# Linear attention and two expert layers on one core: where the attention outputs of odd chunks are made, and who takes them out of PSUM

## The chip, the core and the metric

The kernel runs on one core of a Trainium2 chip. The metric is the device time of one execution in microseconds, and the median of several runs is quoted. Engines run their own instruction streams and wait for each other through semaphores: TensorE (PE; its weight loads are listed as PEld), VectorE (DVE), ScalarE (ACT), GpSimd (POOL) and SyncE (SP), which issues the DMAs here.

## What is computed

The reference is a recurrent attention with a decaying state, per batch (4) and head (8), over 768 tokens of 48 numbers:

```
for t in range(S):
    y[t] = r[t] @ (state + (u*k[t]) v[t]^T)
    state = w[t][:, None] * state + k[t] v[t]^T
```

All y, laid out as 3072 tokens x 384, go through two layers: h = x @ w_in, g = h * clip(h+3, 0, 6) / 6, x = g @ w_out (inner width 2048), and then (x @ w_a * x @ w_b) @ w_out (inner width 1536). Everything is float32.

## The kernel before

**Attention** is cut into eight *steps* s (a batch and half of its tokens each), and a step into two *units* x = 0, 1. A unit has two pairs of heads with 384 tokens each. On the partitions a head of a pair has half of the 128 (`head(h)`, 48 rows from 0 or from 64). Tokens are taken in *chunks* of 64; chunks come in twos, an even one (g = 0, partitions 0 to 63 when tokens lie on the partitions, `half(0)`) and an odd one (g = 1, partitions 64 to 127). Each unit owns two PSUM banks, `att_ps[x][:, 0, :]` and `att_ps[x][:, 1, :]`.

Of a step's work, this matters here:
- `first` and `level` (L330, L345) make scores inside the chunks; VectorE takes them into `A` (`take_first`, `take_scores`) and scales the r and k columns in place (`raise_level`).
- `updates` (L372) makes the chunks' state updates, and `sum_states` on VectorE (L517) runs through them one after another, so that each chunk has the state in front of it.
- `outputs(s, x)` (L385) makes y. Its first loop (L391) is the own part: 24 products v^T A, contracted over the 64 tokens of half g, into bank g, partitions of head h. Its second loop (L403) adds what the state in front of the chunk gives: for each of the chunks m (10 in even steps, 12 in odd ones, where the carried state comes in) and both heads a product contracted over the rows of head h, into bank m % 2, partitions of head h. Between the two loops stands a wait of PE for its own first loop (`s_local`).
- `take_y(s, x)` on ScalarE (L628) copies y from PSUM to `X`, in two instructions of 128 x 384 per unit, the last of the four into `Y3`, from which six DMAs (`pack`, L245) move the fourth pair into the gaps of `X`.

A float32 product is two MATMUL and two LDWEIGHTS instructions in the trace: the 24 of the first loop are 48, the 20 or 24 of the second 40 or 48.

**The layers** go in tiles n of 128 inner columns over a block of tokens (384 tokens in the first block, then mostly 512). `hidden(n)` (L410) makes h with 9 products, `hidden_read` (ScalarE), `gate` (VectorE), `gate_hi` (ScalarE) and `gate_lo` (VectorE) turn it into a gated tile in two parts, and `project(n)` (L437) adds it to the outputs with 9 products. While attention runs there is one bank for h: `hidden(n)` waits until `gate(n-1)` is done.

**The order** is written out by hand in all engines over places (s, i), i = 0 to 7 (`places`, L215), one tile n = 8(s-1) + i - 1 at each place. PE at place i: an attention part, `hidden(n)`, sometimes another attention part, `project(n-1)`. Place 0 has `first` of both units, places 1 to 5 the levels, 6 the updates. At place 7:

```
                    else:
                        outputs(s, 0)
                if n is not None:
                    hidden(n)
...
                    if i == 7:
                        outputs(s, 1)
                if n:
                    project(n - 1)
```

`first(s + 1, x)` then waits until y of the unit is taken (L335) and until ScalarE has made its inputs (`bonus`, L599). ScalarE's order at place 7 is `gate_hi(n-1)`, `bonus(s+1, 0)`, `take_y(s, 0)`, `bonus(s+1, 1)`, `hidden_read(n)`, `take_y(s, 1)` (L701 to L718). VectorE's is `gate_lo(n-1)`, `gate(n)`; at place 6 it is `gate_lo`, `sum_states(s, 0)`, `gate`, `sum_states(s, 1)`; at place 0 `gate_lo`, then `take_first` and `raise_level` of each unit, `gate`. The tokens of a new block are split in two parts by `split_hi` (ScalarE, L647), which waits for the step's `pack`, and `split_lo` (VectorE, L536); block 0 is split at place (1, 0), blocks 1, 2, 3 at (3, 0), (5, 0), (7, 0), each just before `hidden` needs it.

After step 7 the tiles go on alone, from about 417 us of the 1062 on.

Of the kernel before, what the change touches and what calls it, by code (L numbers as in the profile page):

```python
# [55 lines left out]
def build(nc, rkw_d, v_d, u_d, mask_d, first_d, ident_d, w1_d, w2_d, out_d):  # L56
# [5 lines left out]
    with top:  # L62
# [64 lines left out]
        s_up = [sem(f"level_raised{x}") for x in range(2)]  # L127
        s_sum = [sem(f"state_summed{x}") for x in range(2)]
        s_local = sem("own_chunk_done")
        s_yev = sem("y_taken")  # L130
        s_pack = sem("y_packed")
        s_slice = [sem(f"slice_loaded{n}") for n in range(NF1 + NF2)]
        s_whi, s_wlo = sem("weights_hi"), sem("weights_lo")
# [81 lines left out]
        def places():  # L215

            for s in range(NSTEP + 1):
                for i in range(NPLACE if s < NSTEP else 1):
                    n = NPLACE * (s - 1) + i - 1
                    yield s, i, n if n >= 0 else None  # L220

        block = top.enter_context(nc.Block())

        @block.sync
        def _(sp):
            def load_rk(s, x):
                at, i = place_of(s, x), (2 * s + x) % 4
                sp.dma_start(cols(slice(0, P), at, 2 * S), rkw_d[s, x, :, 0:2 * S]).then_inc(s_rk[i], 16)

            def load_w(s, x):  # L230
                at, i = place_of(s, x) + 2 * S, (2 * s + x) % 4
                sp.dma_start(cols(slice(0, P), at, S), rkw_d[s, x, :, 2 * S:3 * S]).then_inc(s_w[i], 16)

            def load_v(s, x):

                at, i = place_of(s, x) + 2 * S, (2 * s + x) % 4
                sp.wait_ge(s_up[x], NL * s + 1)
                sp.wait_ge(s_t[x], s + 1)
                sp.dma_start(cols(slice(0, P), at, S), v_d[s, x]).then_inc(s_v[i], 16)

            def load_slice(n):
                src = w1_d[n] if n < NF1 else w2_d[n - NF1]
                sp.dma_start(slice_raw(n), src).then_inc(s_slice[n], 16)

            def pack(s):  # L245
                sp.wait_ge(s_yev, 4 * (s + 1))
                for i in range(KT):
                    for half in range(2):
                        dst = X[64 * half + 48:64 * half + 64, i, s * SEG:(s + 1) * SEG]
                        src = Y3[64 * half + 16 * i:64 * half + 16 * i + 16, :]  # L250
                        sp.dma_start(dst, src).then_inc(s_pack, 16)

            load_rk(0, 0)
            sp.dma_start(u_sb[:], u_d).then_inc(s_u, 16)
            sp.dma_start(first_mask[:], first_d).then_inc(s_first, 16)
            load_rk(0, 1)
            load_w(0, 0)
            sp.dma_start(mask[:], mask_d).then_inc(s_mask, 16)
            load_w(0, 1)
            sp.dma_start(ident[:], ident_d).then_inc(s_ident, 16)  # L260
            for x in range(2):
                load_v(0, x)
            for x in range(2):
                load_rk(1, x)
                load_w(1, x)
            for n in range(NF1):
                sp.wait_ge(s_slot[1], 2 + n // 2 if n < 14 else 8)
                load_slice(n)
            for s in range(1, NSTEP + 1):
                pack(s - 1)  # L270
                for x in range(2):
                    if s + 1 < NSTEP:
                        sp.wait_ge(s_slot[x], NSLOT * s)
                        load_rk(s + 1, x)
                        load_w(s + 1, x)
                for x in range(2):
                    if s < NSTEP:
                        load_v(s, x)

            for n in range(NF1, NF1 + NF2):  # L280
                m = n - NF1 - NLATE
                if m < 0:
                    sp.wait_ge(s_pack, 16 * 6 * NSTEP)
                else:
                    sp.wait_ge(s_o, N1 - NF1 + w1_tiles_below(m))
                load_slice(n)

            for t in range(NB2):
                for k in range(KT):
                    sp.wait_ge(s_ev, KT * (NB1 + t) + k + 1)  # L290
                    sp.dma_start(out_d[:, k, t * TB:(t + 1) * TB], X[:, k, t * TB:(t + 1) * TB]).then_inc(s_out, 16)
            sp.wait_ge(s_out, 16 * KT * NB2)
# [36 lines left out]
        def _(pe):  # L329
            def first(s, x):  # L330

                r_at, k_at, e_at = place_of(s, x), decay_at(x), EVEN_R + x
                pe.wait_ge(s_bonus[x], 3 * (s + 1))
                if s:
                    pe.wait_ge(s_yev, 4 * (s - 1) + 2 * (x + 1))  # L335
                for c in range(NT):
                    for h in range(2):
                        for g in range(2):
                            at = c * P + g * C
                            queries = AP(rkwd, HP * h * WID + r_at + at + 1, [[WID, D], [e_at - r_at - 1, 2], [2, HALF]])  # L340
                            last = nc.tensor.matmul(att_ps[x][half(g), h, c * C:(c + 1) * C],  # L341
                                                    cols(head(h), k_at + at, C), queries, start=True, stop=True)
                last.then_inc(s_slot[x], 1)
# [38 lines left out]
                                                    start=True, stop=True)  # L382
                last.then_inc(s_slot[x], 1)

            def outputs(s, x):  # L385
                r_at = place_of(s, x)
                pe.wait_ge(s_sum[x], sums_before(s + 1))
                for c in range(NT):
                    for g in range(2):
                        for h in range(2):  # L390
                            last = nc.tensor.matmul(att_ps[x][head(h), g, c * C:(c + 1) * C],  # L391
                                                    cols(half(g), r_at + 2 * S + c * P + HP * h, D),
                                                    A[x][half(g), h, c, :],
                                                    start=(c == 0), stop=False, skip_group_check=True)
                last.then_inc(s_local, 1)
                pe.wait_ge(s_local, 2 * s + x + 1)
                for m in (2, 1, 4, 3, 8, 5, 10, 7, 0, 9, 6, 11):
                    a, n = divmod(m, NCS)
                    if n == 0 and s % 2 == 0:
                        continue  # L400
                    for h in range(2):
                        state = carry[x][head(h), a, :] if n == 0 else cols(head(h), r_at + S + m * D, D)
                        last = nc.tensor.matmul(att_ps[x][head(h), m % 2, m // 2 * C:(m // 2 + 1) * C],  # L403
                                                state, cols(head(h), r_at + m * C, C),
                                                start=False, stop=True, skip_group_check=True)
                last.then_inc(s_slot[x], 1)
# [3 lines left out]
            def hidden(n):  # L410
# [12 lines left out]
                elif n > NMIX + 3:  # L423
                    pe.wait_ge(s_g, n - 3)
                elif n > NMIX:
                    pe.wait_ge(s_yev, 4 * NSTEP)
                elif n:
                    pe.wait_ge(s_g, n)
                for half, i in enumerate(hidden_banks(n)):
# [22 lines left out]
            for s, i, n in places():  # L452
                if s < NSTEP:
# [6 lines left out]
                    elif i == 6:  # L460
                        for x in range(2):
                            updates(s, x)
                    else:
                        outputs(s, 0)
                if n is not None:
                    hidden(n)
                if s < NSTEP:
# [1 line left out]
                        for x in range(2):  # L469
                            turn_keys(s, x)  # L470
                    if i == 7:
                        outputs(s, 1)
                if n:
                    project(n - 1)
            for n in range(NMIX, N1):
# [10 lines left out]
        def _(dve):  # L486
# [30 lines left out]
            def sum_states(s, x):  # L517
# [4 lines left out]
                for n in range(1, NCS + 1 - s % 2):  # L522
                    for a in range(2):
# [9 lines left out]
                                                           op0=ALU.mult, op1=ALU.add).then_inc(s_sum[x], 1)  # L533
                        done += 1

            def split_lo(t):  # L536
                XB, at, w = XS[x_buffer(t)], STARTS[t], BLOCKS[t]
                for k in range(KT):
# [24 lines left out]
            for s, i, n in places():  # L563
# [17 lines left out]
                    gate(n)  # L581
                if s < NSTEP and i == 6:
                    sum_states(s, 1)
                if s == 1 and i == 0:
                    split_lo(0)
                for t in range(1, NB1):
# [11 lines left out]
        def _(act):  # L598
# [28 lines left out]

            def take_y(s, x):  # L628
                act.wait_ge(s_slot[x], NSLOT * (s + 1))
                for a in range(2):  # L630
                    j = 2 * x + a
                    if j == NPAIR - 1:
                        if s:
                            act.wait_ge(s_pack, 16 * 6 * s)
                        dst = Y3[:]
                    else:
                        dst = X[:, j, s * SEG:(s + 1) * SEG]
                    src = AP(att_ps[x], a * NT // 2 * C, [[1024, P], [C, NT // 2], [512, 2], [1, C]])
                    act.wait_ge(s_yev, 4 * s + j)
                    nc.scalar.activation(dst.rearrange("p (c g t) -> p c g t", c=NT // 2, g=2), src,  # L640
                                         ACT.Copy).then_inc(s_yev, 1)

            def fill_hi(n):
                act.wait_ge(s_slice[n], 16)
# [53 lines left out]
            for s, i, n in places():  # L698
# [6 lines left out]
                        take_top(s, x)  # L705
                if s < NSTEP and i == 7:
                    if s + 1 < NSTEP:
                        bonus(s + 1, 0)
                    take_y(s, 0)
                    if s + 1 < NSTEP:  # L710
                        bonus(s + 1, 1)
                if n is not None:
                    hidden_read(n)
                if s < NSTEP and i == TOP:
                    for x in range(2):
                        take_turned(s, x)
                if s < NSTEP and i == 7:
                    take_y(s, 1)  # L718
                if s == 0 and i > 5 or s == 1 and i < 6:
                    j = NPLACE * s + i - 6  # L720
                    fill_hi(2 * j)
# [75 lines left out]
```

## Time and profile before

| | |
|---|---|
| median of 3 runs | 1067.81 us (1065.94 to 1068.16) |
| the profiled execution | 1063.87 us |
| its span, first to last instruction | 1062.1 us, mean granted clock 0.987 |
| PE busy | 1022.5 us (96%) |
| DVE, ACT, POOL busy | 453.4, 349.5, 125.2 us |
| L391 (own part), PE busy | 15.5 us, 768 instructions |
| L403 (states in front), PE busy | 24.0 us + 4.0 us, 704 instructions |
| L640 (y out of PSUM), ACT busy | 11.8 + 3.9 us, 32 instructions |

Times below are microseconds from the start of the span. A row of the timeline is a run of equal instructions: its start, how long it took from the first start to the last end, engine, line, operation, output and inputs, shape, count, and in brackets the idle time before it and what ended it. PE's rows overlap a little, since the next products start while the last ones drain; so the distance from one row's start to the next is what a row costs.

### The profile page before, as it was taken

How to read it: one execution, taken by the hardware profiler on the slowest of the kernel's cores; microseconds unless marked ns; L12 is line 12 of the kernel's file. 1: busy time of each engine (PE TensorE's matmuls, PEld its weight loads, DVE VectorE, ACT ScalarE, POOL GpSimd, SP SyncE). 2: the span in 40 equal slices, each digit the busy share in tenths (PEclk: the TensorE clock that was granted, in tenths of full speed). 3: DMA queues.
4: the chain of work that ended last, by engine and by line, in shares of the span. 5: the costliest groups of instructions: out<-in, count | busy, mean ns of one | idle time of the engine just before them, and what ended most of it. 6: DMA issues, size and time to landing. Idle time of an engine off the chain costs nothing.

```text
span 1062.1 us, 25784 instructions
## 1 busy us (share of the span) xinstructions
PE 1022.5 (96%) x11576; PEld 872.4 (82%) x11576; DVE 453.4 (43%) x761; ACT 349.5 (33%) x603; POOL 125.2 (12%) x129
## 2 busy tenths in 40 slices
PE   5699899999999999999999999999999999999998
PEld 5688888787878777899999988888888888888886
DVE  6495867575747573434434423223222222232221
ACT  1445153434342433433435432212212221221222
POOL 2272620202010200200001530000000000000000
PEclk9979899999999999999999999999999999999999
DMA  6631211111112000000002300000000000000000
GB/s 216 244 121 47 83 55 74 61 69 67 63 33 97 23 17 22 31 1 1 2 1 89 130 5 1 4 27 1 30 1 1 30 0 1 30 1 1 30 1 30
DMA packets 15756, 46.21 MB, mean 44 GB/s; under 512 B 2720, under 2 KB 3616, under 8 KB 15648
## 3 DMA queue, kind: packets, MB, share of 16 engines
q1 hardware_dynamic: 15648, 44.58, 11.7%
q8 instruction: 91, 1.49, 0.6%
q14 instruction: 17, 0.14, 0.0%
HBM read 38.67 MB, written 4.72 MB: 41 GB/s over the span
## 4 chain that ended last, share of the span: by engine, by line
PE 92%; DVE 4%; issue 2%; ACT 1%; DMA 0%; ACTq 0%; DVEq 0%
PE h_ps L432 47%; PE acc_ps L447 33%; PE att_ps L355 5%; DVE rkwd L515 2%; PE att_ps L403 2%; PE att_ps L391 1%; PE att_ps L367 1%; PE att_ps L380 1%; PE att_ps L341 1%; DVE A L489 1%; DVE A L501 1%; DMA rkwd<-rkw_in 0%; ACT G L685 0%; DVE G L556 0%; DVE act L548 0%
## 5 line engine op out<-in xcount | busy, mean ns | idle before, releaser
L432 PE MATMUL h_ps<-XS,W_rest 128*128 128x512 f32 x1080 | 258.3, 392 | 0.0
L432 PEld LDWEIGHTS h_ps<-XS,W_rest 128*128 128x128 f32 x1080 | 202.8, 188 | 45.8
L432 PE MATMUL h_ps<-XS,W 128*128 128x384 f32 (+1 forms) x1008 | 231.2, 375 | 5.4 <-issue 4.9
L447 PE MATMUL acc_ps<-G,W 128*128 128x384 f32 (+1 forms) x1008 | 222.5, 365 | 0.0
L556 DVE TENSOR_TENSOR G<-act,G 128x512 fp32r<-128x512 f32 (+1 forms) x184 | 125.3, 681 | 193.2 <-ACT G L685 193.2
L432 PEld LDWEIGHTS h_ps<-XS,W 128*128 128x128 f32 x1008 | 183.8, 193 | 24.7 <-issue 5.7
L447 PEld LDWEIGHTS acc_ps<-G,W 128*128 128x128 f32 x1008 | 183.8, 190 | 19.8
L685 ACT ACTIVATE G<-act 128x512 fp32r<-128x512 f32 (+1 forms) x184 | 109.4, 595 | 195.4 <-PE acc_ps L447 108.6
L551 DVE TENSOR_TENSOR act<-act,h_ps 128x512 f32<-128x512 f32 x72 | 49.5, 688 | 288.7 <-ACT act L674 288.7
L674 ACT ACTIVATE act<-h_ps 128x512 f32<-128x512 f32 x72 | 43.0, 597 | 284.6 <-PE h_ps L432 284.6
L447 PE MATMUL acc_ps<-G,W_rest 128*128 128x512 f32 x540 | 134.1, 393 | 0.8 <-DVE G L556 0.8
L672 ACT ACTIVATE act<-h_ps,three 128x384 f32<-128x384 f32 (+1 forms) x112 | 70.1, 626 | 166.7 <-PE h_ps L432 166.7
L447 PEld LDWEIGHTS acc_ps<-G,W_rest 128*128 128x128 f32 x540 | 101.3, 188 | 24.0 <-ACT G L685 1.2
L548 DVE SCALAR_TENSOR_TENSOR act<-act,h_ps 128x384 f32<-128x384 f32 (+1 forms) x112 | 68.2, 609 | 95.2 <-ACT act L672 95.2
L515 DVE TENSOR_TENSOR rkwd<-rkwd 128x768 f32<-128x768 f32 x96 | 103.0, 1080 | 0.8 <-PE att_ps L355 0.8
L355 PEld LDWEIGHTS att_ps<-rkwd 48*64 48x64 f32 x3840 | 70.2, 150 | 28.7 <-issue 20.5
L355 PE MATMUL att_ps<-rkwd 48*64 48x32 f32 x3840 | 75.9, 233 | 15.2 <-DVE rkwd L515 12.6
L311 POOL TENSOR_TENSOR rkwd<-rkwd 128x384 f32<-128x384 f32 (+2 forms) x96 | 56.9, 596 | 259.6 <-PE att_ps L341 246.1
L432 PE MATMUL h_ps<-XS,W_first 128*128 128x512 f32 x216 | 51.6, 392 | 0.0
L432 PEld LDWEIGHTS h_ps<-XS,W_first 128*128 128x128 f32 x216 | 40.5, 188 | 9.0
L317 POOL TENSOR_TENSOR W_rest<-W_rest_raw,W_rest 128x1152 fp32r<-128x1152 f32 x10 | 27.0, 2706 | 158.5 <-ACT W_rest L645 158.5
L501 DVE COPY_PREDICATED A<-mask,att_ps 128x384 f32<-128x384 int32 x64 | 43.5, 679 | 3.8 <-PE att_ps L355 3.8
(40 smaller groups left out, 472.8 us busy)
## 6 DMA issues: line engine op xcount, KB each, us to landing
rkwd<-rkw_in SPq DMA_DIRECT2D x16, 768.0 KB, 6.2
rkwd<-rkw_in SPq DMA_DIRECT2D x16, 384.0 KB, 6.8
rkwd<-v_in SPq DMA_DIRECT2D x16, 384.0 KB, 5.9
W_raw<-w_in SPq DMA_DIRECT2D x16, 384.0 KB, 6.1
W_rest_raw<-w_in SPq DMA_DIRECT2D x10, 576.0 KB, 3.6
out<-X SPq DMA_DIRECT2D x18, 256.0 KB, 2.2
X<-Y SPq DMA_DIRECT2D x48, 24.0 KB, 1.9
W_first_raw<-w_in SPq DMA_DIRECT2D x2, 576.0 KB, 4.2
```

Of the source, the lines that this page charges most:

```text
L311: ins = nc.gpsimd.tensor_tensor(dst, AP(rkwd, at, [[WID, P], [2, n]]), AP(rkwd, at + 1, [[WID, P], [2, n]]), ALU.mult)
L355: last = nc.tensor.matmul(att_ps[x][half(g), h, c * n:(c + 1) * n], cols(head(h), S + at, C), queries, start=True, stop=True)
L432: last = nc.tensor.matmul(h_ps[i][:, 0:w], weights(second, f, wp, half * DM + k * P), XS[x_buffer(t)][:, xp, k, 0:w], start=(p == 0 and k ...
L447: last = nc.tensor.matmul(acc_ps[:, k, 0:w], weights(second, f, wp, at + k * P), G[buffer(n)][:, gp, 0:w], start=(f == 0 and p == 0), stop ...
L501: nc.vector.copy_predicated(out, mk, dt).then_inc(s_taken[x], 1)
L515: nc.vector.tensor_tensor(qk, qk, tt, ALU.mult).then_inc(s_up[x], 1)
L548: nc.vector.scalar_tensor_tensor(a, a, 6.0, h_ps[hidden_banks(n)[0]][:, 0:w], op0=ALU.min, op1=ALU.mult).then_inc(s_g, 1)
L551: nc.vector.tensor_tensor(a, a, h_ps[hidden_banks(n)[1]][:, 0:w], ALU.mult).then_inc(s_g, 1)
L556: nc.vector.tensor_tensor(g[:, 1, 0:w], act_sb[buffer(n)][:, 0:w], g[:, 0, 0:w].bitcast(fp32), ALU.subtract).then_inc(s_glo, 1)
L672: nc.scalar.activation(a, bank, ACT.Relu, bias=three[:, 0:1]).then_inc(s_r, 1)
L674: nc.scalar.activation(a, bank, ACT.Copy).then_inc(s_r, 1)
L685: nc.scalar.activation(G[buffer(n)][:, 0, 0:w], act_sb[buffer(n)][:, 0:w], ACT.Copy).then_inc(s_ghi, 1)
```

## The change

The outputs of odd chunks are made in the partitions of the other head of the pair: in the own part head h of half g goes to `head((h + g) % 2)`, in the part of the states in front to `head((h + m) % 2)`. `outputs` is cut in two, `own_chunks` and `chunks_in_front`. At place 7 PE no longer has `outputs(s, 0)` ahead of `hidden(n)`; behind `hidden(n)` come the own chunks of both units and then the states in front of both.

y is taken by two engines. ScalarE takes the even chunks (bank 0, all 128 partitions): one instruction of 384 columns for unit 0, two of 192 for unit 1. VectorE takes the odd chunks (bank 1) with the halves crossed back: for each piece two copies of 64 partitions, two of 384 columns for unit 0 and four of 192 for unit 1. ScalarE's order at place 7 becomes `gate_hi(n-1)`, `bonus` of both units, `hidden_read(n)`, `take_y` of both units; VectorE's `gate_lo(n-1)`, `gate(n)`, `take_odd_y` of both units. The one semaphore of y becomes two, for which `pack`, `first` and the first tile behind the attention wait.

```
-                if s:
-                    pe.wait_ge(s_yev, 4 * (s - 1) + 2 * (x + 1))
+                if s:
+                    pe.wait_ge(s_yeven, 3 * (s - 1) + 1 + 2 * x)
+                    pe.wait_ge(s_yodd, 6 * (s - 1) + 2 + 4 * x)
...
-            def outputs(s, x):
-                r_at = place_of(s, x)
+            def own_chunks(s, x):
+                v_at = place_of(s, x) + 2 * S
                 pe.wait_ge(s_sum[x], sums_before(s + 1))
...
-                            last = nc.tensor.matmul(att_ps[x][head(h), g, c * C:(c + 1) * C],
+                            last = nc.tensor.matmul(att_ps[x][head((h + g) % 2), g, c * C:(c + 1) * C],
...
+            def chunks_in_front(s, x):
+                r_at = place_of(s, x)
+                pe.wait_ge(s_sum[x], sums_before(s + 1))
                 pe.wait_ge(s_local, 2 * s + x + 1)
                 for m in (2, 1, 4, 3, 8, 5, 10, 7, 0, 9, 6, 11):
...
-                        last = nc.tensor.matmul(att_ps[x][head(h), m % 2, m // 2 * C:(m // 2 + 1) * C],
+                        last = nc.tensor.matmul(att_ps[x][head((h + m) % 2), m % 2, m // 2 * C:(m // 2 + 1) * C],
...
-                    else:
-                        outputs(s, 0)
                 if n is not None:
                     hidden(n)
...
                     if i == 7:
-                        outputs(s, 1)
+                        for x in range(2):
+                            own_chunks(s, x)
+                        for x in range(2):
+                            chunks_in_front(s, x)
...
+            def take_odd_y(s, x):
+                dve.wait_ge(s_slot[x], NSLOT * (s + 1))
+                for to, pairs in y_places(s, x):
+                    if to is Y3 and s:
+                        dve.wait_ge(s_pack, 16 * 6 * s)
+                    for h in range(2):
+                        nc.vector.tensor_copy(y_out(to, s, x, half(h), 1), y_in(x, half(1 - h), 1, pairs)).then_inc(s_yodd, 1)
...
-                for a in range(2):
...
+                for to, pairs in y_places(s, x):
+                    if to is Y3 and s:
+                        act.wait_ge(s_pack, 16 * 6 * s)
+                    nc.scalar.activation(y_out(to, s, x, slice(0, P), 0), y_in(x, slice(0, P), 0, pairs),
+                                         ACT.Copy).then_inc(s_yeven, 1)
```

## Rows read from the trace of the kernel before

**Rows 1.** The page: busy times, and TensorE's granted clock in 40 slices of 26.6 us.

```profile
PE 1022.5 (96%) x11576; PEld 872.4 (82%) x11576; DVE 453.4 (43%) x761; ACT 349.5 (33%) x603; POOL 125.2 (12%) x129
...
PEclk9979899999999999999999999999999999999999
```

**Rows 2.** The page: the chain that ended last, by engine.

```profile
PE 92%; DVE 4%; issue 2%; ACT 1%; DMA 0%; ACTq 0%; DVEq 0%
```

**Rows 3.** Timeline of PE, step 2 (even), places 6 to 8, blocks of 384.

```profile
140.75 1.73 PE L447 MATMUL acc_ps<-G,W 128*128 128x384 f32 x9
142.41 0.89 PE L391 MATMUL att_ps<-A,rkwd 64*48 64x64 f32 x48
143.38 1.32 PE L403 MATMUL att_ps<-rkwd 48*48 48x64 f32 x40
144.63 1.84 PE L432 MATMUL h_ps<-XS,W 128*128 128x384 f32 x9
...
148.63 1.85 PE L447 MATMUL acc_ps<-G,W 128*128 128x384 f32 x9
150.41 1.64 PE L341 MATMUL att_ps<-rkwd 48*64 48x64 f32 x96
```

**Rows 4.** Timeline of PE, step 3 (odd), places 6 and 7, blocks of 512.

```profile
192.18 2.26 PE L447 MATMUL acc_ps<-G,W 128*128 128x512 f32 x9
194.38 0.89 PE L391 MATMUL att_ps<-A,rkwd 64*48 64x64 f32 x48
...
201.56 2.38 PE L447 MATMUL acc_ps<-G,W 128*128 128x512 f32 x9
```

**Rows 5.** Line L403: duration ns min/median/max; what PE's queue waited for.

```profile
L403 PE MATMUL att_ps<-rkwd x640: 216/216/338, 41.6 to 416.2; 48*48 48x64 f32 x160
...
  PE att_ps L391: 3.9, 16
```

**Rows 6.** Timeline of DVE, step 2, places 6 to 8.

```profile
141.57 0.55 DVE L548 SCALAR_TENSOR_TENSOR act<-act,h_ps 128x384 f32<-128x384 f32 x1 [0.43 <-ACT act L672]
142.04 0.32 DVE L528 COPY rkwd<-att_ps 128x48 f32<-128x48 f32 x2
...
143.68 0.43 DVE L532 SCALAR_TENSOR_TENSOR carry<-rkwd,att_ps 128x48 f32<-128x48 f32 x2
144.03 0.55 DVE L556 TENSOR_TENSOR G<-act,G 128x384 fp32r<-128x384 f32 x1
...
151.14 0.56 DVE L556 TENSOR_TENSOR G<-act,G 128x384 fp32r<-128x384 f32 x1 [2.80 <-ACT G L685]
...
157.30 2.10 DVE L540 TENSOR_TENSOR XS<-X,XS 128x512 fp32r<-128x512 f32 x3
```

**Rows 7.** Timeline of ACT, step 2, places 7 and 8.

```profile
143.00 1.16 ACT L609 ACTIVATE rkwd<-rkwd,u_sb 128x384 f32<-128x384 f32 x2
144.06 0.55 ACT L610 ACTIVATE rkwd<-rkwd 128x384 f32<-128x384 f32 x1
...
149.33 0.49 ACT L640 ACTIVATE Y<-att_ps 128x384 f32<-128x384 f32 x1
150.58 0.53 ACT L685 ACTIVATE G<-act 128x384 fp32r<-128x384 f32 x1 [0.76 <-PE acc_ps L447]
...
155.72 1.67 ACT L659 ACTIVATE XS<-X 128x512 fp32r<-128x512 f32 x3 [1.26 <-DMA X<-Y]
```

**Rows 8.** Groups by shape: reads of PSUM by DVE and ACT (mean ns behind the bar).

```profile
L489 DVE COPY_PREDICATED A<-first_mask,att_ps 128x768 f32<-128x768 int32 x16 | 30.4, 1901 | 14.4 <-PE att_ps L341 14.4
...
L640 ACT ACTIVATE X<-att_ps 128x384 f32<-128x384 f32 x24 | 11.8, 491 | 15.7 <-PE att_ps L403 15.2
```

**Rows 9.** Timeline of PE, the places where PE waits around a step's end.

```profile
48.55 1.07 PE L341 MATMUL att_ps<-rkwd 48*64 48x64 f32 x56 [1.50 <-issue]
...
159.49 2.33 PE L432 MATMUL h_ps<-XS,W 128*128 128x512 f32 x9 [1.54 <-issue]
```

**Rows 10.** Timeline of PE, the same nine products at the lower clock.

```profile
126.32 3.00 PE L432 MATMUL h_ps<-XS,W 128*128 128x384 f32 x9
```

More of the change, by code:

```diff
@@ L129, in build @@
         s_local = sem("own_chunk_done")
-        s_yev = sem("y_taken")
+        s_yeven, s_yodd = sem("even_y_taken"), sem("odd_y_taken")
         s_pack = sem("y_packed")
@@ L220, in places, with y_places, y_out, y_in @@
                     yield s, i, n if n >= 0 else None
+        def y_places(s, x):
+            return ((X, (0, 1)),) if x == 0 else ((X, (0,)), (Y3, (1,)))
+        def y_out(to, s, x, rows, g):
+            if to is Y3:
+                return Y3[rows, :].rearrange("p (c g t) -> p g c t", g=2, t=C)[:, g]
+            out = X[rows, 2 * x:2 * x + 2 - x, s * SEG:(s + 1) * SEG].rearrange("p a (c g t) -> p g a c t", g=2, t=C)[:, g]
+            return out if x == 0 else out[:, 0]
+        def y_in(x, rows, g, pairs):
+            n = NT // 2
+            src = att_ps[x][rows, g, pairs[0] * n * C:(pairs[-1] + 1) * n * C]
+            return src.rearrange("p (a c t) -> p a c t", c=n, t=C) if len(pairs) == 2 else src.rearrange("p (c t) -> p c t", t=C)
         block = top.enter_context(nc.Block())
@@ L245, in pack @@
             def pack(s):
-                sp.wait_ge(s_yev, 4 * (s + 1))
+                sp.wait_ge(s_yeven, 3 * (s + 1))
+                sp.wait_ge(s_yodd, 6 * (s + 1))
                 for i in range(KT):
@@ L390, in outputs @@
                         for h in range(2):
-                            last = nc.tensor.matmul(att_ps[x][head(h), g, c * C:(c + 1) * C],
-                                                    cols(half(g), r_at + 2 * S + c * P + HP * h, D),
+                            last = nc.tensor.matmul(att_ps[x][head((h + g) % 2), g, c * C:(c + 1) * C],
+                                                    cols(half(g), v_at + c * P + HP * h, D),
                                                     A[x][half(g), h, c, :],
@@ L425, in hidden @@
                 elif n > NMIX:
-                    pe.wait_ge(s_yev, 4 * NSTEP)
+                    pe.wait_ge(s_yeven, 3 * NSTEP)
+                    pe.wait_ge(s_yodd, 6 * NSTEP)
                 elif n:
@@ L583, in _ @@
                     sum_states(s, 1)
+                if s < NSTEP and i == 7:
+                    for x in range(2):
+                        take_odd_y(s, x)
                 if s == 1 and i == 0:
@@ L629, in take_y @@
                 act.wait_ge(s_slot[x], NSLOT * (s + 1))
-                for a in range(2):
-                    j = 2 * x + a
-                    if j == NPAIR - 1:
-                        if s:
[L634 to L641, printed above, removed]
+                for to, pairs in y_places(s, x):
[3 more added lines that the diff above has]
+                                         ACT.Copy).then_inc(s_yeven, 1)
             def fill_hi(n):
@@ L707, in _ @@
                     if s + 1 < NSTEP:
[L708 to L711, printed above, removed]
+                        for x in range(2):
+                            bonus(s + 1, x)
                 if n is not None:
@@ L717, in _ @@
                 if s < NSTEP and i == 7:
-                    take_y(s, 1)
+                    for x in range(2):
+                        take_y(s, x)
                 if s == 0 and i > 5 or s == 1 and i < 6:
```

## The prediction

> **What bounds the kernel now.** The page comes first: TensorE is busy for 96% of the span, the other engines for less than half [rows 1]. That average mixes two stages, so the next view is the chain that ended last: 92% of it is PE's own work, 4% VectorE's [rows 2]. So a microsecond of PE's time at a place where PE waits for nobody is a microsecond of the result. The change touches place 7 of each step, so the timeline of PE there decides [rows 3, 4]. It shows no idle bracket in step 2 or in step 3: outputs, `hidden`, outputs, `project` follow each other directly, and what the outputs cost is read as the distance from start to start. DVE and ACT at the same place [rows 6, 7] have to be read for who could become late once PE is faster.
>
> **How fast the small products go.** In L391 48 instructions take 0.89 us [rows 3]; one lasts 0.216 us [the same median for L403 in rows 5], so 47 follow in 0.67 us, 14.3 ns apart. In L403 40 take 1.32 us: 39 in 1.10 us, 28.3 ns apart. Operand widths are nearly the same, so width doesn't explain the factor of two. The code does: L391 uses four combinations of contracted half and output half, L403 only two (half 0 to half 0, 1 to 1). Each combination, a quarter of the array, starts an instruction every 57 ns in both loops (4 x 14.3, 2 x 28.3). I take the quarter as the unit that is busy. With the halves crossed, even chunks of L403 use two quarters and odd chunks the other two, and its order alternates even and odd chunks.
>
> **PE, place 7, steps 1 to 7.**
> - Own part: the four quarters are still used evenly, only in another order. 96 instructions in 24 rounds of 56 ns: 1.34 us for both units, as before.
> - States in front: in odd steps 48 instructions per unit on four quarters are 12 rounds, for both units 24 rounds = 1.34 us (before: 48 rounds, 2.69 us). In even steps chunks 0 and 6 are left out, so the quarters of odd chunks carry six chunks and the others four. The fuller ones decide: again 24 rounds, 1.34 us (before: 40 rounds, 2.24 us). Gain 1.34 us in odd, 0.90 us in even steps.
> - The wait for the own part: L391 to L403 is 0.97 us from start to start [rows 3], 0.30 us more than its 12 rounds; PE's queue lists this wait 16 times, 3.9 us [rows 5]. Behind the change the own part of unit 1 (0.67 us) stands between unit 0's own part and its use, and unit 0's states in front (0.67 us) do the same for unit 1. Both cover 0.30 us. Gain 0.60 us a step.
> - Going from small products to large ones costs 0.13 us (L403 to L432: 1.25 us less 20 rounds of 56 ns), the way back some 0.1 us where nine large ones stand alone: L447 at 148.63 to L341 is 1.78 us, the same nine at 140.75 take 1.66 us [rows 3]. `hidden(n)` now follows `project(n-2)` directly, so one of each goes: about 0.24 us.
>
> In whole sums: before, from the first L391 to the last `project` 6.22 us in step 2 [rows 3], 7.18 us in step 3 [rows 4]; less the bare `hidden` (1.66 and, by the 512 row ahead, 2.20 us) 4.56 and 4.98 us. After: 48 rounds + 0.13 = 2.82 us. Gains 1.74 (even) and 2.16 us (odd); 3 x 1.74 + 4 x 2.16 = **13.9 us**.
>
> **Is anything late at the new times?** Step 2, blocks of 384, is the tightest:
> - `hidden(n)` moves to 142.41 and needs `gate(n-1)`: done at 141.57 + 0.55 = 142.12 [rows 6]. Cover 0.3 us; in blocks of 512 more.
> - The own part starts at 142.41 + 1.66 = 144.07, unit 1's at 144.74. `sum_states(s, 1)` ends at 143.68 + 0.43 = 144.11 [rows 6]. No wait.
> - Then `project` at 146.89 and `first` at 148.67 instead of 150.41. Unit 0's y is complete at about 146.3, unit 1's at 147.0.
> - ACT: `bonus` takes 1.61 us per unit [rows 7]; both from 143.00 on end at 146.2. `hidden_read` stands behind both instead of one, and so does `gate(n)` on DVE, at about 146.8 to 147.4; it is wanted by `hidden(n+1)` only after `first`. Even chunks then cost ACT 0.49 us [rows 8] and twice some 0.3 us: done at 148.0, ahead of `first`.
> - DVE: no row has a plain copy of 384 columns from PSUM. L548 reads PSUM at this size with 0.47 us to the next start, two L528 copies of 48 columns take 0.32 us together [rows 6]. From these 0.47 us for 384 and an estimated 0.29 us for 192: 2 x 0.47 + 4 x 0.29 = 2.1 us, from 147.3 to 149.4. Bounds: not under 1.0 us (six times L528's 0.16); above, by L489 with 1.90 us for 768 columns [rows 8], 0.95 and 0.5 us, in sum 3.9 us. I take 2.1, the nearest in kind.
> - `first(s+1, 0)` at 148.67 finds its y taken (148.3). `first(s+1, 1)`, 0.75 us later, needs the last copy at 149.4: 0.1 us late in steps 1 and 2. Blocks of 512 give half a microsecond more.
> - Behind the copies DVE has `gate_lo`, the first two masks and `raise_level`, which the levels wait for. Today `gate_lo` waits 2.80 us for ACT [rows 6], which waits for `project` [rows 7]; this gap takes the copies. `project` will end at 148.74, `gate_lo` could start at 149.4: just when DVE is free. What covers the copies is this gap, and nothing of it is left in steps 1 and 2.
> - SP: `pack` waits for all of y, and the loads of the next step queue behind its six DMAs. y ends at 149.4 instead of 149.82 [rows 7], 0.4 us earlier, while PE wants the new block 1.74 us earlier. In step 2 this matters: ACT waited 1.26 us for these DMAs at 155.72, DVE's split began at 157.30 [rows 6, 7], PE's at 159.49 after 1.54 us of idleness [rows 9]. With ACT at 155.3 its first third is done at about 155.9, when DVE would come at 155.56: 0.3 us lost. Blocks 2 and 3 need packs of an earlier step; for them the chain through DVE alone counts, and it moves with PE. Loads and inputs of the next step aren't needed for most of a step.
>
> The extra semaphores add a wait to `first`, `pack` and the first lone tile; those are met by the same moment and cost nothing of their own. Small losses: 0.1 + 0.1 + 0.3 = 0.5 us.
>
> **Step 0** has no tiles, so little of the above holds: PE waits there for DVE's sums, and at 48.55 for 1.50 us with no releaser named [rows 9]. y would be complete and packed about half a microsecond earlier. I take a gain of 0.4 us, bounds -1.0 (a lower clock or the same idleness a little longer) and 1.5 (that idleness gone).
>
> **Sum:** 13.9 + 0.4 - 0.5 = 13.8 us. The profiled execution (1063.87 us) would become 1050.1 us. It lies 3.9 us under the median of the runs, 1067.81 us, against which I predict: **1054.0 us**.
>
> **Rivals.**
> - *A, no widening.* Row 0-63 and row 64-127 products of one chunk write the same bank at once; what sets 28.3 ns could be that, and not the quarter. Then L403 stays at its rounds, and only the wait and the transitions go: 0.84 us x 7 - 0.1 = 5.8 us, 1062.0 us. Against it: L403 already alternates banks from chunk to chunk, so a limit by bank would let two chunks run side by side, and they don't. The Trainium skill ("TensorEngine Tiling (Array Packing)", Gotcha 1: PSUM Pressure) speaks for A: it says that different row tiles cannot use one PSUM bank simultaneously; by that rule the time would be A's. The trace of before can't refute it outright, its rates favour the quarter. Chance 0.11.
> - *B, VectorE's copies become the wait.* At the upper bound (3.9 us) `first` and the mask chain are late by 1.8 us in steps 1 and 2 and by some 1.2 us in steps 3 to 6: 8.4 us lost, 1062.4 us; between, all times from 1056 on. For it: the cover is used up exactly; against: L548 costs half of that bound. Chance 0.12.
> - *C, slower by the same queue.* It decides once the copies hold DVE for over 4.6 us a step (2.1 + 0.5 of slack + 2.0 of gain). If each of the six, wide or narrow, cost 0.95 us, it were 5.7 us: 2 x 3.6 + 4 x 3.1 = 19.6 us lost, 1073.6 us. Nothing in rows 6 points there. Chance 0.04.
> - *D, nothing comes through*: what PE saves reappears in the waits for DVE in the levels or in the splits (within 0.2%, about what a measurement of this kernel can tell from no change). Around the outputs PE's timeline is unbroken [rows 3, 4], so 0.03.
>
> **The numbers.** The forecast has 0.70: 1054.0 us. Below: step 0 at its better bound (-1.1), and fewer falls of the clock. Slices 3 and 5 show them [rows 1]; the nine products took 3.00 instead of 1.84 us at the lower clock [rows 3, 10], and where gaps shift, two or three such stretches can go (or come), 1.2 us each for nine products alone. That makes 1048.5. Above: the same the other way, and most of B: 1061.0. A, C and D stay out (0.18). Faster 0.70 + 0.11 + 0.12 - 0.01 = 0.92, same 0.04, slower 0.04.
>
> **What the profile after would show.** Right: L403's instructions 14 ns apart, in 1.5 us for 80 to 96 of both units; no wait of L403 for L391; place 7 from the start of `hidden` to that of `project` at about 4.5 us (384) and 5.0 us (512); VectorE's six copies in 2.1 us, with `gate_lo` close behind; `first` without a bracket from step 3 on. Wrong: L403 still at 28 ns (A); `first` or the masks with brackets that name the new copies (B, C); the 1.54 us ahead of block 1's first `hidden` growing by as much as place 7 lost (D); or `hidden` at place 7 waiting for `gate`, whose cover of 0.3 us I count as enough.

## The result, and the profile after

The changed kernel takes 1054.19 us (median of 5 runs, 1052.89 to 1055.10); the kernel before, on the same chip, 1065.94 us (5 runs). The ratio is 0.989, with a 95% interval of 0.9871 to 0.9908: faster by 11.8 us. On a second chip (e0 below) it was 0.9923 (0.9907 to 0.9939). The forecast was 1054.0 us, with 13.8 us of gain. The profiled execution took 1054.89 us, its span 1053.1 us, 9.0 us less than that of before.

The page after, busy times and granted clock, beside [rows 1]:

```profile
PE 1010.6 (96%) x11576; PEld 864.3 (82%) x11576; DVE 474.3 (45%) x809; ACT 342.2 (32%) x595; POOL 126.0 (12%) x129
...
PEclk9999899999999999999999999999999999999999
```

PE does the same number of instructions in 11.9 us less busy time; DVE has 48 instructions and 20.9 us more, its six copies in each of eight steps among them.

The timeline of PE in step 2, places 6 to 8, beside [rows 3] (L455 is `hidden`, L470 `project`, L409 the own chunks, L425 the states in front, L358 `first`):

```profile
139.19 1.73 PE L470 MATMUL acc_ps<-G,W 128*128 128x384 f32 x9
140.75 1.75 PE L455 MATMUL h_ps<-XS,W 128*128 128x384 f32 x9
142.43 1.56 PE L409 MATMUL att_ps<-A,rkwd 64*48 64x64 f32 x96
143.81 1.52 PE L425 MATMUL att_ps<-rkwd 48*48 48x64 f32 x80
145.26 1.85 PE L470 MATMUL acc_ps<-G,W 128*128 128x384 f32 x9
147.04 0.94 PE L358 MATMUL att_ps<-rkwd 48*64 48x64 f32 x48
148.50 0.93 PE L358 MATMUL att_ps<-rkwd 48*64 48x64 f32 x48 [0.52 <-DVE Y L566]
...
156.97 4.18 PE L455 MATMUL h_ps<-XS,W 128*128 128x512 f32 x9 [1.32 <-issue]
```

The 80 instructions of L425 start within 1.52 - 0.22 = 1.30 us, 16.5 ns apart on average (before: 28.3), and they follow L409 without a bracket. In step 3, an odd one, the 96 start between 198.11 and 199.42 us, 13.8 ns apart. From `hidden` to `project` it is 145.26 - 140.75 = 4.51 us; about 4.5 was forecast. So place 7 in step 2 is as predicted to 0.03 us. Two things are not: `first` of unit 1 waits 0.52 us for VectorE's last copy (0.1 was counted), and the `hidden` at 156.97, which had a wait already before, now runs at the lower granted clock (4.18 us against 2.33 in [rows 9]).

The same place in step 4:

```profile
247.20 1.56 PE L409 MATMUL att_ps<-A,rkwd 64*48 64x64 f32 x96
248.58 1.19 PE L425 MATMUL att_ps<-rkwd 48*48 48x64 f32 x64
250.71 0.55 PE L425 MATMUL att_ps<-rkwd 48*48 48x64 f32 x16 [0.94 <-issue]
251.19 2.37 PE L470 MATMUL acc_ps<-G,W 128*128 128x512 f32 x9
```

After 64 of 80 instructions PE stands still for 0.94 us; "issue" says that the profile shows nothing it waited for. No program wait stands there. The same happens in steps 1 (1.38 us, at 96.33) and 7 (1.32 us, at 406.92) and in no other: 3.64 us that no step of the prediction had.

DVE in step 2, beside [rows 6] (L566 is the copy of odd chunks, L588 `gate_lo`):

```profile
145.07 0.56 DVE L580 SCALAR_TENSOR_TENSOR act<-act,h_ps 128x384 f32<-128x384 f32 x1 [2.06 <-ACT act L700]
145.66 1.92 DVE L566 COPY X<-att_ps 64x384 f32<-64x384 f32 x4
147.61 0.74 DVE L566 COPY Y<-att_ps 64x192 f32<-64x192 f32 x2
148.39 1.00 DVE L588 TENSOR_TENSOR G<-act,G 128x384 fp32r<-128x384 f32 x1
```

The copies last from 145.66 to 148.35, 2.69 us instead of the estimated 2.1; `gate_lo` follows at once. The gap that was to cover them is used up, and 0.6 us more.

**Place by place** (start of `hidden` after, less that of before, from the two timelines):

```
hidden at place        (1,1)   (2,0)   (3,0)   (4,0)   (5,0)   (6,0)   (7,0)   (8,0)
after less before, us  +0.42   -0.12   -2.62   -1.94   -2.61   -6.38   -8.17   -9.00
```

Steps 3, 5 and 6 can be read between places of equal clock: step 3 takes -1.94 - 0.26 = -2.20 us (its early places stood at +0.26), step 5 -6.44 + 4.16 = -2.28, step 6 -8.29 + 6.44 = -1.85; forecast -2.16, -2.16 and -1.74. Steps 1, 4 and 7 bring 0.5 to 0.7 us each instead of 2.16, 1.74 and 2.16: their idle stretch (1.38, 0.94 and 1.32 us) is most of what is missing. Step 0 loses 0.42 us. Steps 2 to 5 also gain and lose by the lower clock: before, it lay from 112.99 to 116.4, from 126.64 to 130.06 and from 266.59 to 270.0, after from 111.87 to 118.7 and from 156.25 to 163.07.

### The profile page after: what moved, and what is told of

Same layout as the page of the kernel before. It is cut to its first block, busy times and chain, and to the rows that moved or that the text cites. A ratio compares the mean times of both kernels' runs of the same rounds, so it can differ in the third digit from the quotient of the medians.

```text
span 1053.1 us, 25828 instructions
## 1 busy us (share of the span) xinstructions
PE 1010.6 (96%) x11576; PEld 864.3 (82%) x11576; DVE 474.3 (45%) x809; ACT 342.2 (32%) x595; POOL 126.0 (12%) x129
## 3 DMA queue, kind: packets, MB, share of 16 engines
q8 instruction: 92, 1.51, 0.6%
## 4 chain that ended last, share of the span: by engine, by line
PE 89%; DVE 6%; issue 3%; ACT 1%; DMA 0%; ACTq 0%; DVEq 0%
PE h_ps L455 47%; PE acc_ps L470 32%; PE att_ps L372 5%; DVE rkwd L539 3%; PE att_ps L384 1%; PE att_ps L425 1%; PE att_ps L397 1%; PE att_ps L409 1%; PE att_ps L358 1%; DVE A L525 1%; DVE A L513 1%; DMA rkwd<-rkw_in 0%; ACT G L713 0%; ACT rkwd L644 0%; DVE act L580 0%
## 5 line engine op out<-in xcount | busy, mean ns | idle before, releaser
L455 PE MATMUL h_ps<-XS,W_rest 128*128 128x512 f32 x1080 | 258.3, 392 | 0.0
L455 PEld LDWEIGHTS h_ps<-XS,W_rest 128*128 128x128 f32 x1080 | 202.8, 188 | 45.8
L455 PE MATMUL h_ps<-XS,W 128*128 128x384 f32 (+1 forms) x1008 | 229.5, 373 | 5.1 <-issue 4.7
L470 PE MATMUL acc_ps<-G,W 128*128 128x384 f32 (+1 forms) x1008 | 223.3, 366 | 0.0
L455 PEld LDWEIGHTS h_ps<-XS,W 128*128 128x128 f32 x1008 | 183.0, 192 | 24.8 <-issue 5.5
L588 DVE TENSOR_TENSOR G<-act,G 128x512 fp32r<-128x512 f32 (+1 forms) x184 | 125.8, 684 | 171.5 <-ACT G L713 171.5
L470 PEld LDWEIGHTS acc_ps<-G,W 128*128 128x128 f32 x1008 | 184.6, 191 | 19.6
L470 PE MATMUL acc_ps<-G,W_rest 128*128 128x512 f32 x540 | 134.1, 393 | 0.8 <-DVE G L588 0.8
L470 PEld LDWEIGHTS acc_ps<-G,W_rest 128*128 128x128 f32 x540 | 101.3, 188 | 24.0 <-ACT G L713 1.2
L455 PE MATMUL h_ps<-XS,W_first 128*128 128x512 f32 x216 | 51.6, 392 | 0.0
L455 PEld LDWEIGHTS h_ps<-XS,W_first 128*128 128x128 f32 x216 | 40.5, 188 | 9.0
L333 POOL TENSOR_TENSOR W_rest<-W_rest_raw,W_rest 128x1152 fp32r<-128x1152 f32 x10 | 27.1, 2707 | 158.5 <-ACT W_rest L673 158.5
```

The costliest lines, as they stand in the source:

```text
L455: last = nc.tensor.matmul(h_ps[i][:, 0:w], weights(second, f, wp, half * DM + k * P), XS[x_buffer(t)][:, xp, k, 0:w], start=(p == 0 and k ...
L470: last = nc.tensor.matmul(acc_ps[:, k, 0:w], weights(second, f, wp, at + k * P), G[buffer(n)][:, gp, 0:w], start=(f == 0 and p == 0), stop ...
L588: nc.vector.tensor_tensor(g[:, 1, 0:w], act_sb[buffer(n)][:, 0:w], g[:, 0, 0:w].bitcast(fp32), ALU.subtract).then_inc(s_glo, 1)
```

## The experiments

Two readings are tried: that the quarters, and not the new order, make L425 faster, and that the idle stretches are PE waiting for its next instructions. For the second the trace has a count. With all of PE's instructions in order of start (MATMUL, LDWEIGHTS and semaphore instructions), the first product behind the idle stretch is

```
after, step 1:  number  4035 = 15 x 256 + 195
after, step 4:  number 10691 = 41 x 256 + 195
after, step 7:  number 17347 = 67 x 256 + 195
```

and the stretches with "issue" in step 0, before and after, come at 194 or 195 above a multiple of 256 too. The page's part on DMA queues has the carrier:

```profile
q8 instruction: 92, 1.51, 0.6%
```

92 packets for 1.51 MB are 16.4 KB each. 92 x 256 = 23,552 is just over the 23,526 instructions that the trace has of PE, so a packet is 256 of them.

The trace also has the time of each packet. The 15th, 41st and 67th are the only packets of any queue that start between the own chunks and `project` of steps 1, 4 and 7. They were in at 95.04, 249.20 and 405.67 us, and PE went on at 96.33, 250.70 and 406.92, which is 1.29, 1.50 and 1.25 us later. In all nine traces no block begins sooner than 1.18 us after its packet is in (counted from 194 above a multiple of 256, the k-th packet for the k-th multiple). So the stretches are a wait for instructions; what fills the 1.2 to 1.5 us behind the packet is not shown.

From one block's beginning to the next, PE took 3.43, 3.05 and 3.33 us in the three steps with a stretch, while the small products behind each other use 256 up in about 1.8 us (128 MATMUL and 128 LDWEIGHTS, 14 ns a pair). The Trainium skill ("Runtime: NRT & Kernel Launch", Instruction fetch mechanics) says that an engine's instructions come in blocks of 16 KiB, 256 instructions, by a DMA queue of its own while the current block is executed, and that crossing a boundary is mostly hidden. The block size agrees with the 16.4 KB here; the hiding holds for this loop in the kernel before, where at most 96 small MATMULs (192 instructions) run without nine large ones between them, and not after, where 176 or 192 do (352 or 384 instructions).

**e1: the halves not crossed.** All else stays as changed: order, the split in two functions, two engines.

```
-  matmul(att_ps[x][head((h + g) % 2), g, ...
+  matmul(att_ps[x][head(h), g, ...
-  matmul(att_ps[x][head((h + m) % 2), m % 2, ...
+  matmul(att_ps[x][head(h), m % 2, ...
-  tensor_copy(y_out(to, s, x, half(h), 1), y_in(x, half(1 - h), 1, pairs))
+  tensor_copy(y_out(to, s, x, half(h), 1), y_in(x, half(h), 1, pairs))
```

> The changed kernel with the halves not crossed: outputs of odd chunks stay in their own head's half, the order and the two evicting engines stay as changed. Theory of the quarters (each combination of contracted half and output half is busy for 56 ns per instruction): the states in front fall back to two quarters and 28 ns per instruction, 2.24 us (even steps) and 2.69 us (odd) for both units instead of 1.34 us, so 3 x 0.90 + 4 x 1.34 = 8.1 us more in steps 1 to 7; the three idle stretches without a releaser in this loop (1.38, 0.94, 1.32 us in the changed kernel) go or shrink, because instructions are used up more slowly. In sum 1058 to 1062 us. Rival (the new order and the two units in one slot made the loop faster, not the quarters): 14 ns stay and the time stays at 1054 us.

Measured: 1063.66 us (10 runs; before on that chip 1065.21, ratio 0.9991, 0.9971 to 1.0012). PE in step 2, with the stretch in L425 over all steps (times counted for both parts of PE) below it:

```profile
146.66 1.56 PE L409 MATMUL att_ps<-A,rkwd 64*48 64x64 f32 x96
148.03 2.42 PE L425 MATMUL att_ps<-rkwd 48*48 48x64 f32 x80
```

```profile
  issue: 1.4, 4
```

L425 takes 2.42 us instead of 1.52: 0.90 us more, to the hundredth what the theory says for an even step. The stretches shrink to 0.29 us in step 1 and 0.24 us in step 4, as 28 ns a product leave more time for a fetch, and none is left in step 7. The order alone is not the reason of the faster loop, and the bank isn't either: the two kernels write the same banks in the same order. What the order gives by itself shows from the `project` ahead of place 7 to the one in it: in step 6 that is 8.94 us before, 8.01 in e1 and 7.11 in the changed kernel, in step 3 it is 9.38, 8.46 and 7.12. So the order is worth 0.92 to 0.93 us (forecast 0.84), and the crossing another 0.90 us in an even and 1.34 us in an odd step, as forecast.

The time is above the expected range, and by itself it shows no gain over the kernel before. In the profiled run step 1 began 6 us late, by a lengthening of step 0 that the last section shows; the runs scatter over 6 us, and whether the others had it is not recorded.

**e2: the halves crossed, in the old order.**

```
+                    else:
+                        own_chunks(s, 0)
+                        chunks_in_front(s, 0)
                 if n is not None:
                     hidden(n)
...
-                        for x in range(2):
-                            own_chunks(s, x)
-                        for x in range(2):
-                            chunks_in_front(s, x)
+                        own_chunks(s, 1)
+                        chunks_in_front(s, 1)
```

ScalarE's and VectorE's takes of unit 0 go back ahead of `hidden_read(n)` and `gate(n)`.

> The halves crossed and taken by two engines, but in the old order of place 7: own part and states in front of unit 0, hidden, the same of unit 1, project. Theory: the loop of states in front runs at 14 ns; the wait for the own part (0.30 us, twice a step) and two changes between small and large products (0.24 us) come back, 0.84 x 7 = 5.9 us more; and the three idle stretches (3.6 us in all) go, because no more than 192 small instructions follow each other without nine large products between, if these stretches are PE waiting for its next 256 instructions. 1056 to 1057 us. Rival on the idle stretches (they belong to the loop itself, a wait or the writes of four quarters into two banks): they stay in unit 1's loop, and the time is 1060 us.

Measured: 1057.59 us (7 runs), ratio 0.9934 (0.9913 to 0.9955); 0.6 us above the expected range. PE in step 4, and who let L425 wait:

```profile
246.92 0.89 PE L409 MATMUL att_ps<-A,rkwd 64*48 64x64 f32 x48
247.98 0.89 PE L425 MATMUL att_ps<-rkwd 48*48 48x64 f32 x40 [0.18 <-PE att_ps L409]
248.80 2.36 PE L455 MATMUL h_ps<-XS,W 128*128 128x512 f32 x9
251.09 0.89 PE L409 MATMUL att_ps<-A,rkwd 64*48 64x64 f32 x48
252.16 0.89 PE L425 MATMUL att_ps<-rkwd 48*48 48x64 f32 x40 [0.18 <-PE att_ps L409]
```

40 instructions start in 0.67 us, 17 ns apart: the crossing works in the old order too. No stretch above 0.18 us is left in L425, in any step, so the rival on the stretches falls. What returns is the wait for the own part, twice a step. It costs more than I had read off: L409 to L425 is 1.06 us, 0.39 more than 12 rounds. From the `project` ahead of place 7 to the one in it, step 6 takes 8.25 us, against 7.11 in the changed kernel: 1.14 us a step instead of 0.84.

**e3: 128 instructions more in step 0.** 32 float32 products (`SHIFT` is 8) into a bank that is written anew before anyone reads it.

```
                         for x in range(2):
                             turn_keys(s, x)
+                        if s == 0:
+                            k_at = place_of(0, 0) + S
+                            for c in range(SHIFT):
+                                for h in range(2):
+                                    for g in range(2):
+                                        nc.tensor.matmul(acc_ps[half(g), h, 0:D], cols(head(h), k_at + g * C, C),
+                                                         ident[head(h), 0:D], start=True, stop=True)
```

> The changed kernel with 32 products more in step 0 (64 MATMUL and 64 LDWEIGHTS, 128 instructions, into a PSUM bank that nobody reads before it is written anew). In the changed kernel all three idle stretches of the loop of states in front come at the same count of PE's instructions: 195 above a multiple of 256. Theory (PE waits for the next 256 instructions, which take about 3 us to fetch from the moment the last ones begin, while the small products use 256 up in 1.8 us): the stretches stay at 195 above a multiple of 256, so they leave steps 1, 4 and 7 and come up in step 3 and less in step 6 or 5, 0.3 to 1.4 us each. The time is 1052 to 1056 us. Rival (they belong to a place of the program: unit 1's loop in steps 1, 4 and 7): they stay there, at 67 above a multiple of 256.

Measured: 1058.21 us (8 runs), ratio 0.9937 (0.9916 to 0.9958); above the expected range, with step 1 late by 8 us in the profile (last section). The stretches in the loop (L426 here) are now one of 1.54 us in step 3, one of 0.29 us in step 1 and one of 0.76 us in step 0, at 48.20, and none in steps 4 and 7:

```profile
206.37 0.31 PE L426 MATMUL att_ps<-rkwd 48*48 48x64 f32 x3 [1.54 <-issue]
```

All three stand at 194 or 195 above a multiple of 256 again, and end 1.36 to 1.59 us after their packet is in. A place of the program would have kept its stretch; the count took it along. That is what the theory says, though the one in step 0 and the rest in step 1 were not foreseen, and nothing came up in steps 5 and 6.

**e0: the changed kernel again,** beside the next three on one chip.

> The changed kernel as it is, beside the next three, so that they can be compared on one chip. 1053 to 1057 us, with the idle stretches in the loop of states in front again at 195 above a multiple of 256 of PE's instructions, in steps 1, 4 and 7, 3 to 4 us in all. If they depended on chance (memory traffic), they would come in other steps.

Measured: 1056.53 us (6 runs; before there 1064.74), ratio 0.9923 (0.9907 to 0.9939). The stretches came in steps 1, 4 and 7 again, 1.18, 1.21 and 1.05 us, at the same numbers (195): not chance. PE went on 1.30, 1.21 and 1.53 us after the packet.

**e5: unit 0's own chunks ahead of hidden(n).**

```
+                    else:
+                        own_chunks(s, 0)
                 if n is not None:
                     hidden(n)
...
-                        for x in range(2):
-                            own_chunks(s, x)
+                        own_chunks(s, 1)
                         for x in range(2):
                             chunks_in_front(s, x)
```

> The changed kernel, but the own chunks of unit 0 stand ahead of hidden(n) again, so that no more than 288 small instructions of the outputs follow each other instead of 384. Theory (fetching of instructions): the idle stretches go or fall under 0.3 us each, 3.6 us less, and two more changes between small and large products a step cost 0.24 to 0.36 us, 1.7 to 2.5 us in all: 1 to 2 us less than the changed kernel. Rival (the stretches belong to the loop): they stay and the time is 2 us longer.

Measured: 1053.16 us (4 runs, 1053.02 to 1054.14), 3.4 us less than e0; ratio to before 0.9891 (0.9872 to 0.9910). PE in step 4:

```profile
242.68 0.89 PE L409 MATMUL att_ps<-A,rkwd 64*48 64x64 f32 x48
243.50 2.37 PE L455 MATMUL h_ps<-XS,W 128*128 128x512 f32 x9
245.79 0.89 PE L409 MATMUL att_ps<-A,rkwd 64*48 64x64 f32 x48
246.50 1.52 PE L425 MATMUL att_ps<-rkwd 48*48 48x64 f32 x80
247.95 2.37 PE L470 MATMUL acc_ps<-G,W 128*128 128x512 f32 x9
```

No stretch is left in L425. Breaking the row of small products costs 0.35 us a step: from the `project` ahead of place 7 to the one in it, steps 3, 5 and 6 take 7.47 us, against 7.12 in e0 (step 2: 6.40 against 6.10). In seven steps that is some 2.3 us, and the stretches took 3.4 us in e0. That explains 1.1 us of the 3.4 gained; the rest is not traced. It lies between runs whose granted clocks fall at different places, and e0's own runs span 4 us.

**e4: ScalarE takes all of unit 0.**

```
+                    for h in range(2) if x == 0 else ():
+                        nc.scalar.activation(y_out(to, s, x, half(h), 1), y_in(x, half(1 - h), 1, pairs),
+                                             ACT.Copy).then_inc(s_yeven, 1)
...
-                    for x in range(2):
-                        take_odd_y(s, x)
+                    take_odd_y(s, 1)
```

> The changed kernel, but ScalarE takes all of unit 0's outputs (the odd chunks in two crossed copies of 64 x 384) and VectorE only the odd chunks of unit 1. VectorE's copies took 2.7 us a step in the changed kernel, 0.6 us more than estimated; here both engines are done about 1.3 us earlier. Theory (the copies cost only where nothing covers them: 0.52 us of waiting in first and 0.34 us in the first level, in step 2): 0.8 to 1.5 us less than the changed kernel. Rival (they cost in every step, as the chain of masks starts later): 5 us less or more than that. If they cost nothing: no difference.

Measured: 1055.27 us (6 runs), 1.3 us less than e0; the two ratios, 0.9911 (0.9895 to 0.9928) and e0's, overlap, so the sum stays unclear. The trace shows the part: DVE and PE in step 2,

```profile
146.27 0.74 DVE L567 COPY X<-att_ps 64x192 f32<-64x192 f32 x2
147.04 0.74 DVE L567 COPY Y<-att_ps 64x192 f32<-64x192 f32 x2
148.39 0.56 DVE L589 TENSOR_TENSOR G<-act,G 128x384 fp32r<-128x384 f32 x1 [0.60 <-ACT G L716]
```

```profile
147.67 1.64 PE L359 MATMUL att_ps<-rkwd 48*64 48x64 f32 x96
...
154.30 0.90 PE L373 MATMUL att_ps<-rkwd 48*64 48x32 f32 x48 [0.82 <-DVE rkwd L540]
```

The copies end 0.60 us before `gate_lo` can start, `first` has no bracket, and the wait in the first level is 0.82 us, as it was in the kernel before, instead of 1.16. So VectorE's copies cost the changed kernel 0.52 + 0.34 us in step 2, and no wait of PE in another step names them.

**e6: both.**

> The two edits together: unit 0's own chunks ahead of hidden(n), unit 0's outputs taken by ScalarE alone. If their gains add, 2 to 3.5 us less than the changed kernel; if the copies mattered only while PE was held at the wrong moment, no more than the better of the two.

Measured: 1053.17 us (4 runs), ratio 0.9890 (0.9871 to 0.9908): no better than e5 alone. The gains don't add here that a measurement could tell. In e5's profile there was little left for e4's edit to take away: in step 2 `first` waits 0.16 us for the copies and the first level 0.70 us. e5 and e6 are the fastest versions of this study.

## Why the prediction was right, and where it was not

The time lay 0.2 us from the forecast, the gain 2.0 us under it on the first chip and 5.6 us under it on the second (8.2 us). That the time came so close is luck: the forecast was counted down from 1067.81 us, and beside the changed kernel the kernel before took 1065.94, 1.9 us less, which hides the 2.0 us missing from the gain. By its steps:

- **Quarters.** Right. L425 at 13.8 ns in an odd and 16.5 ns in an even step with all quarters in use, 28 without the crossing (e1), and the 0.90 us of an even step found again exactly. Rival A falls: both halves write one bank in L425 with and without the crossing, and the rate doubles with the quarters. The Trainium skill ("TensorEngine Tiling (Array Packing)", Gotcha 1: PSUM Pressure) says that different row tiles can't use a PSUM bank at the same time; no limit of that kind shows in this loop, which runs at the rate of four quarters.
- **The wait for the own part and the changes between small and large products.** Right in kind. The order alone gives 0.92 to 0.93 us a step (e1 against the kernel before), and going back to the old order with crossed halves costs 1.14 us (e2), where the sum had 0.84 for either.
- **Place 7.** Right: 4.51 us in step 2, forecast 4.48; from the `project` ahead to the one in it 7.12 us in steps 3 and 5, forecast 2.20 + 2.20 + 2.82 = 7.22.
- **"It shows no idle bracket", carried over to the time after.** This step failed. The sum took for granted that PE can be fed at 14 ns a product for as long as the row lasts. Instructions come 256 at a time, and a row of 352 or 384 small ones uses a block up before the next is there, when the block begins in the row's first part. Cost 3.64 us in the profiled run, in three steps of seven; e3 moved it, e5 took it away, and the packets of the instruction queue show each stretch ending 1.25 to 1.50 us after its block is in.
- **VectorE's copies.** The term was mis-sized: 2.69 us a step instead of 2.1, 0.57 us for 384 columns and 0.37 for 192. They don't overlap as the L548 and L528 that the estimate came from. Cost in step 2: 0.52 us in `first` (0.1 counted) and 0.34 us in the first level (0.1 counted). Rival B was right in its place and small in its size; C and D have no support.
- **Step 0.** Mis-sized: a loss of 0.42 us in the profiled run where a gain of 0.4 was taken. The reason that it named did not come: y is complete at 47.50 us, where it was at 47.52, not half a microsecond earlier. Nor did its better bound, "that idleness gone": the stretch of 1.50 us without a releaser is 1.44 us after, at the same count of instructions. It is a fetch as well: the packet was in at 47.33, and PE went on at 48.76.
- **The new block in step 2.** The 0.3 us of loss did not come: PE's wait ahead of it is 1.32 us, and was 1.54. From the `project` of place 6 to this `hidden` PE has the higher clock in both, but for 0.7 us after in which it is idle. Step 2 takes 17.78 us there (139.19 to 156.97), against 18.74 before (140.75 to 159.49): 0.96 us gained, where 1.74 - 0.5 = 1.24 was forecast.
- **The range.** Its bounds don't add up from the parts that it names: downwards 1.1 + 3 x 1.2 = 4.7 us give 1049.3, not 1048.5; upwards 1.4 + 3.6 = 5.0 us leave 2.0 us for "most of B", which has 8.4.

Summed: 13.9 - 3.64 - 0.42 - 0.86 = 9.0 us, the difference of the two spans. That it comes out so closely is in part luck, as the clock fell in other places before and after. From place (2,0) to (3,2) the changed kernel lost 0.38 us, where 1.74 - 0.86 = 0.88 was to be gained; from (5,1) to (5,2) it gained 1.55 us, where the clock fell in the kernel before alone. The two nearly cancel, and no run separates them.

## What to carry to other kernels

Small products in a row run as fast as the fullest quarter of the array lets them, so spread contracted halves and output halves evenly over all four. Here the order of issue alternated between them; another order was not tried. Then look at the stream of instructions: count how many stand behind each other between large products, since a fast row can outrun the fetch; a wait without a releaser at a fixed count above a multiple of 256 is its sign, and splitting the row with large products removed it here. An engine that gets new work in a gap should be costed with rows of the same operation and form, because here the gap was used up to the last half microsecond.

## What was not expected

The stretches without a releaser, told above: 3.05 to 3.43 us from one block of 256 instructions to the next. Step 3 of the changed kernel shows when they stay away. The 32nd packet started at 192.13 us, while PE was in the large products ahead of the row, and so PE went from the 31st to the 32nd block in 2.53 us (195.94 to 198.47) without a stop.

A slow split in step 0, which may be one reason why the times scatter. In e1's profile VectorE splits the first block of tokens at 57.33, when POOL's work on the weights (L333) has just begun at 56.61:

```profile
57.33 5.64 DVE L572 TENSOR_TENSOR XS<-X,XS 128x384 fp32r<-128x384 f32 x3 [1.41 <-ACT XS L687]
```

```profile
56.61 8.06 POOL L333 TENSOR_TENSOR W<-W_raw,W 128x768 fp32r<-128x768 f32 x4
```

Three pieces take 5.64 us, and PE's first `hidden` waits 5.55 us for them. In the changed kernel the same three began at 54.64, ahead of POOL's work, and took 2.01 us. So a delay of under 3 us in step 0 becomes 6 us at the first `hidden` (63.13 against 56.79). The one other profile in which the split began behind POOL's start, e3, shows 6.21 us for it; in the seven others it began ahead and took 1.54 to 2.01 us. That POOL is the cause was not tried by itself, and whether the runs without a profile had it is not known.
